# Attention: POOL normalises both branches of a pair before it pools the values and subtracts the weight slab

**Profile.** The page is one execution under the profiler, slowest core; times in us unless marked ns, Lnnn a source line. Parts: engine busy times, 40 slices in busy tenths (PEclk is TensorE's granted clock), DMA queues, the critical chain, the costliest instruction groups (busy, mean ns, idle before and its releaser), DMA issues.

```text
span 876.7 us, 15753 instructions
## 1 busy us (share of the span) xinstructions
PE 817.0 (93%) x5245; PEld 709.2 (81%) x5246; DVE 438.0 (50%) x898; ACT 382.7 (44%) x751; POOL 190.7 (22%) x208
## 2 busy tenths in 40 slices
PE   4888887899999999999999999997899999999994
PEld 3777776789899889989989988985678888888883
DVE  5677766476565555555556546587541111111110
ACT  2657756455544553453454445571242222222221
POOL 3558777421200100020020020002211111111110
PEclk9969988999999999999999999998899999999998
DMA  9988997111010000000000001220521111111110
GB/s 145 194 157 181 181 189 109 53 30 43 1 37 1 1 36 0 0 36 0 0 0 36 0 0 59 74 97 36 180 85 36 48 36 48 39 43 44 40 36 15
DMA packets 87664, 51.43 MB, mean 59 GB/s; under 512 B 63937, under 2 KB 76737, under 8 KB 87617
## 3 DMA queue, kind: packets, MB, share of 16 engines
q1 hardware_dynamic: 84496, 40.87, 22.3%
q0 software_dynamic: 3120, 9.96, 3.4%
HBM read 41.38 MB, written 9.70 MB: 58 GB/s over the span
## 4 chain that ended last, share of the span: by engine, by line
PE 78%; POOL 5%; SPq 4%; DVE 4%; DMA 3%; issue 3%; ACT 2%; DVEq 0%; POOLq 0%; ACTq 0%
PE ps L1417 8%; PE ps L1527 8%; PE ps L1529 8%; PE ps L1528 8%; PE ps L1418 7%; PE ps L1419 7%; PE ps L1380 7%; PE ps L1385 7%; PE ps L1379 7%; SPq L389 2%; DMA vdraw<-in_v_dram 2%; PE ps L1550 2%; PE ps L1434 1%; PE ps L1261 1%; POOL WA L529 1%
## 5 line engine op out<-in xcount | busy, mean ns | idle before, releaser
L729 ACT ACTIVATE Eb<-ps 128x384 f32<-128x384 f32 x96 | 47.2, 492 | 141.5 <-PE ps L1385 141.4
L1040 DVE TENSOR_SCALAR Tb<-Eb 128x384 f32<-128x384 f32 x96 | 35.4, 369 | 131.6 <-ACT Eb L729 131.6
L1379 PE MATMUL ps<-xh,WA 128*128 128x384 f32 x288 | 97.0, 337 | 0.8 <-DVE xT L944 0.8
L1380 PE MATMUL ps<-xh,WA 128*128 128x384 f32 x288 | 97.7, 339 | 0.0
L1417 PE MATMUL ps<-WA,gh 128*128 128x512 f32 x216 | 86.8, 402 | 1.3 <-DVE gl L991 1.3
L542 POOL TENSOR_TENSOR xl<-xT,xh 128x384 fp32r<-128x384 f32 x24 | 26.7, 1145 | 280.4 <-ACT xh L701 280.4
L1419 PE MATMUL ps<-WA,gl 128*128 128x512 f32 x216 | 85.4, 395 | 0.0
L1418 PE MATMUL ps<-WA,gh 128*128 128x512 f32 x216 | 85.2, 394 | 0.0
L738 ACT ACTIVATE Rb<-Tb 128x384 f32<-128x384 f32 x96 | 50.5, 526 | 60.9 <-DVE Tb L1042 60.9
L1222 DVE TENSOR_TENSOR hTl<-ps,hTh 128x1024 fp32r<-128x1024 f32 x19 | 23.3, 1225 | 96.5 <-ACT hTh L792 96.5
L1050 DVE TENSOR_TENSOR Eb<-Eb,Rb 128x384 f32<-128x384 f32 x96 | 53.7, 560 | 32.6 <-ACT Rb L740 32.6
(11 more groups left out here) (229 smaller groups left out, 1784.3 us busy)
## 6 DMA issues: line engine op xcount, KB each, us to landing
wsraw<-in_moe_w_dram SPq DMA_DIRECT2D x32, 256.0 KB, 3.7
qraw<-in_q_dram SPq DMA_DIRECT2D x32, 144.0 KB, 4.6
kraw<-in_k_dram SPq DMA_DIRECT2D x32, 144.0 KB, 4.6
vdraw<-in_v_dram SPq DMA_DIRECT2D x16, 288.0 KB
y_rows<-yrow SPq DMA_DIRECT2D x6, 768.0 KB, 3.6
vwin<-in_v_dram SPq DMA_DIRECT2D x32, 122.5 KB
Wraw<-in_moe_w_in_dram SPq DMA_DIRECT2D x12, 256.0 KB, 4.7
Wraw<-in_moe_w_out_dram SPq DMA_DIRECT2D x12, 256.0 KB, 6.2
```

The lines of the kernel that those rows point to most:

```text
L1379: pe.matmul(dst, hi, xh[:, kk, :], start=(kk == 0), stop=False)
L1380: pe.matmul(dst, lo, xh[:, kk, :], start=False, stop=False)
```

**Old kernel.**

| what | value |
|---|---|
| median of 3 runs | 879.81 us (878.04 to 882.57) |
| the profiled execution, time | 878.46 us |
| its span | 876.7 us |
| PE busy, of the span | 817.0 us (93%) |
| DVE, ACT, POOL busy | 438.0, 382.7, 190.7 us |
| 59.60 to 70.60 us: DMA share, moved | 0.74, 164 GB/s |
| 70.60 to 98.80 us: DMA share, moved | 0.98, 180 GB/s |
| 137.20 to 170.00 us: DMA share, moved | 0.36, 66 GB/s |
| POOL starts normalise_pooled of pairs 11, 12, 13, 14, 15 | 129.35, 138.91, 149.53, 157.39, 165.95 us |
| POOL, split of x of the first block (L542) | 158.26 us, for 3.87 us |

**Reference program.**

```python
def _attn_ref(q, k, v):                  # (4, 8, 576, 64)
    q_d = q.reshape(B, H, Sd, 4, D).mean(axis=3)      # likewise k_d, v_d
    out_d = sm_attn(q_d, k_d, v_d)                    # pooled branch
    out_up = np.repeat(out_d, 4, axis=2)
    mask = np.abs(pos[:, None] - pos[None, :]) < 4    # local branch
    scores = np.where(mask, scale * q @ k^T, -1e9)
    out_local = softmax(scores) @ v
    return out_up + out_local

def _moe_ref(x, w_in, w_out):
    h = x @ w_in
    sp = np.where(h > 20.0, h, np.log1p(np.exp(np.minimum(h, 20.0))))
    return (h * np.tanh(sp)) @ w_out
```

**Change tried.** In each pair POOL first normalises the local and the pooled probabilities, and then sums the values and subtracts the slab. The waits in the second half of `normalise_local` are moved back by one pair to fit. No operation is added or left out, and the program of the other engines is the same.

```diff
                 for e in range(2):
                     if e:
-                        pool.wait_ge(vsum, p + 1)
-                        wait(pool, w_lo, min(p - SLAB_LO + 1, NWA))
+                        wait(pool, vsum, p)
+                        if p == SPLIT_X + 1:
+                            pool.wait_ge(x_lo, NK)
+                        wait(pool, w_lo, min(p - SLAB_LO, NWA))
...
             def period(p):
+                normalise_local(p)
+                normalise_pooled(p)
                 sum_v(p)
                 if 0 <= p - SLAB_LO < NWA:
                     split_lo(p - SLAB_LO, raw_part(p - SLAB_LO, 0), raw_part(p - SLAB_LO, 1))
-                normalise_local(p)
-                normalise_pooled(p)
```

**Forecast.** Loads were taken to bound the attention stage from about 70 to 137 us, with full DMA engines. Late release +7, last load's slack -3, last pairs -2.5, split of x +2: +3.5 us, so 883 us, range 876 to 889.

**Effect.** The kernel now needs 1.4% more time.

The changed kernel takes 892.28 us (median of 4, 888.21 to 894.48) against 880.11 us before (median of 4). The ratio is 1.0141, 95% interval 1.0105 to 1.0177: slower by 12 us. The profiled execution after took 888.21 us, the shortest of the four, with a span of 886.4 us, 9.7 us more than before.

A forecast was written before the change was run, and what follows sets the result against it.

The forecast's parts named there:

- POOL's 4.5 us and its wait for values leave the path: Attention stage: summing values (2.04 us), subtracting a slab (2.50 us) and 2.37 us idle no longer precede the pooled probabilities.
- the release of the queue moves from ahead of 18.21 us to 29.5 us: Pair 0: the sum, now behind normalisation, releases SyncE's queue at 29.5 us; the q load follows at about 31 us.
- this costs 7 us once, and that the lag then stays as it is: From pair 0: DMA engines idle 7 us; the lag stays, last k load at about 135 instead of 128.28 us.
- a pair cannot run much under 9.4 us while the DMA engines are full: Attention stage, about 70 to 137 us: loads hold a pair to about 9.4 us whatever POOL does.
- 5.5 us come back in the last pairs: End of attention: 3 us slack of the last load, 2.5 us as pairs 12 to 15 skip waiting behind values and slab.
- the split of x costs 2 us at the end: End of attention: the split for the first feed-forward product comes 2.04 us later in its pair, counted as +2 us.
- The other side, a backlog that hides the late release, 874 us: Queue backlog keeps DMA engines full; shorter POOL path wins some 6 us in the last pairs; chance of faster 0.14.

**Why the prediction was right in direction and wrong in size.**

I had forecast 883 us with a range of 876 to 889, 3.5 us slower; it took 892.3 us, 12.2 us slower.

The main cause: the sum of the values does more than feed a product, it frees the one buffer into which the next pair's values are loaded, and behind that load, in SyncE's one queue, stand the weight slab and the next q or k. Normalising first delays that sum, and closes a loop over two pairs: q load issued, 8.8 us until TensorE can turn it, 6.9 us to the pair's normalisation, 4.3 us for normalising, summing and issuing what stands ahead of the next q load. Together 20.0 us for two pairs, where the kernel before took 9.22 us a pair. With a second buffer for the values, and POOL's changed order kept, the kernel took 874.1 us instead of 892.3; with the same buffer the old order took 875.3, 0.5% or about 4 us less than the kernel before, so about 14 of these 18 us are the loop and the rest is a gain that the old order has too. The Trainium skill, page "Trainium Kernel Development and Optimization", section Best Practices, advises double buffering to overlap DMA with compute. These runs agree: the single buffer cost the changed kernel 18 us.

- **That POOL's 4.5 us and its wait for values leave the path.** Right: the waits for values, 15.0 us from 60 to 150 us, vanish. They gave nothing, since TensorE's waits for q and k, 11.4 us there against none before, took their place.
- **That the release of the queue moves from ahead of 18.21 us to 29.5 us, and the first q load behind it from 24.14 to 31 us.** Right: 29.50 and 30.87 us.
- **That this costs 7 us once, and that the lag then stays as it is.** This is the step that failed, the first term of the sum. The lag grew: against the kernel before, the same q or k load went out 6.7 us late in pair 0, 8.5 in pair 4, 13.6 in pair 8 and 17.1 in pair 11, the last, at 145.39 us, where I had said 135 and before it was 128.28. Pair 4 was normalised only 0.5 us late, pair 8 8.3 and pair 12 12.2 us. I took the release as a shift of the first pair, with full DMA engines keeping the pace afterwards. It returns: between 60 and 150 us the queue stood before the values in 7 of 9 pairs (14.8 us), before only in 2. And the lag that I had forecast costs nothing that can be measured: with POOL untouched and the queue held until the pair was normalised, the last k load went out at 134.97 us, just where I had put it, and the kernel took 881.2 us. I read the share of the DMA engines as the bound, and did not follow one q load round from issue to the next release. The trace of the kernel before had the lines for it: the q load stood at 100.27 us, ahead of its pair's normalisation at 101.24, and the change was bound to put it behind.
- **That a pair cannot run much under 9.4 us while the DMA engines are full.** Near the mark: the fastest kernel, with two buffers, had pairs of 8.85 us.
- **That 5.5 us come back in the last pairs.** About 3 did: 12.2 us late at pair 12, 9.1 at pair 15.
- **That the split of x costs 2 us at the end.** It did start another 2.0 us later than its pair. But putting it ahead of the sum gave nothing back (896.6 us), and with the values last in the queue it cost 7 us (885.0 against 877.8): TensorE's product of that pair waits for the sum. No run shows the 2 us, and the forecast had no ground for the term.
- **The other side, a backlog that hides the late release, 874 us.** It was not so in this kernel, and the tests show about when it would be. With POOL untouched and q held back until 1.9 us after POOL starts on the pooled probabilities, the kernel took 881.2 us, no measurable loss; at 3.4 us 885.9, and at 8.9 us 911.5. The changed kernel stands at 4.3 us. By these runs it turns where the loop exceeds two pairs of loading. An estimate from them, 4.3 less 1.9 us: a release some 2.4 us earlier would have cost next to nothing. That was not tried on the changed kernel itself.

Of the two things moved, only one shows a cost. With the sum alone behind the normalisation the kernel took 892.0 us; with the slab alone behind it, 880.2. And moving the values to the end of each group of loads, so that slab and q or k no longer wait for the sum, brought the changed kernel to 877.8 us, 0.4% faster than before; in the kernel before, the same move cost 1% (888.2 us), since there POOL waits for the values ahead of its normalisation (26.8 us from 60 to 150 us, instead of 15.0), and the values stand behind a q or k load that waits for TensorE (25.3 us, instead of 4.3).

**What to carry to other kernels.**

Before moving an operation, list what its completion releases, queues of loads above all: an operation that nobody computes with in a hurry can be the one that the next loads stand behind. Then follow one load from its issue round to the issue that it finally permits, and compare this loop, over as many pairs as it spans, with the pace of the loads; in these runs a delay that kept the loop below it was free, and beyond it most pairs paid. If the loop binds, cut the wait with a second buffer or a place later in the queue; changing the order of the loads that wait chooses which engine stops, and here the other choice was 10 us worse. And read what a side operation holds up before moving it ahead of another: 4.3 us of idle time on TensorE cost another 3.2 us at the lower clock.

**What the runs showed of the hardware that I had not expected.**

- The share of the DMA engines in the profile is a poor measure of how much they move. From 98.80 to 137.20 us it was 1.17 in the kernel before, at 182 GB/s, and 0.95 at 180 GB/s in the one whose queue was held until the pair was normalised. The highest rate, 185 GB/s, came at 1.10, in the kernel before with two buffers. A share of 1.08 in the changed kernel looked full, but its loads went out every 10.0 us from pair 5 to pair 11, those of the kernel before every 9.3 us, and those of the kernel before with two buffers every 9.0 us.
- The time of issuing is no measure of it either. The last four groups of four loads of q or k took 4.41 to 4.88 us each to issue before, and 2.70 to 3.14 us in the changed kernel, which looks like a full and an empty queue. But with the values last in the queue they took 2.69 to 3.24 us, at a share of 1.17 and 182 GB/s.
- A short stop of TensorE can cost nearly as much again behind it. With the values last in the queue and the split of x first, TensorE was idle for 4.3 us; its granted clock was then 0.50 from 164 to 172 us, and its work up to the next pair took 10.7 us instead of the 7.5 that it takes, at 1.00, with the sum first and 1.3 us idle. The same is seen in the changed kernel with the split of x first: 4.35 us idle before the same product, and 0.52 us for a product that takes 0.33 us after it recovers.
